# A fused FFT and two-layer kernel: weight preparation moved in the queues of the block-product stage

## What was changed

Five things are moved; the arithmetic of the kernel stays what it is.

1. Output weights: blocks 0 and 1 are loaded early and prepared in the last tiles of stage B; the others at quads given by a table `WO2_AT` (two blocks in quad 1, none in quads 0, 5 and 7). The raw blocks have other places in SBUF, two slots in place of three.
2. Input weights in pass 0: `turned_hi` goes from the end of quads 1 to 4 on ACT to a place before `round_of(g, q, 0)` of quads 2 to 5; `turned_lo` goes from the beginning of quads 2 to 5 on DVE (ahead of the copy `p5`) to their end (ahead of the last remainder of the quad, which stands at the head of the next).
3. Entry of stage C: the last `down_b` of stage B is cut in two halves, the second behind S3 and S4; both `evac_b` come later in ACT's and DVE's queues.
4. Turn from pass to pass: `HIS` and `LOS` are spread otherwise, POOL makes the rests of quad 7 before `back_lo(g, 0)`, and `evac_c(p-1, 0)` stands earlier on ACT and DVE.
5. End: the last four `back` go in the order 0, 1, 2, 3 and not 0, 1, 3, 2; DVE and not POOL makes the last three rests; half s = 1 is stored first, in two DMAs, then s = 0 in two.

```diff
-HIS = {2: (0,), 3: (1, 2), 4: (3, 4), 5: (5,), 6: (6,)}
-LOS = {3: (0,), 4: (1,), 5: (2, 3), 6: (4, 5), 7: (6,)}
+HIS = {2: (0,), 3: (1,), 4: (2,), 5: (3, 4), 6: (5, 6)}
+LOS = {3: (0,), 4: (1,), 5: (2,), 6: (3, 4), 7: (5, 6)}
+WO2_AT = {1: (2, 3), 2: (4,), 3: (5,), 4: (6,), 6: (7,)}
...
@@ SP: loads
+        def load_wo2(i):
+            if i >= 2:
+                sp.wait_ge(o2_lo, i - 1)
+            if i == 6:
+                sp.wait_ge(evens_v, G1)
+            sp.dma_start(raw_o(i), ...).then_inc(o2_in[i % 2], 16)
...
         load_w2(EARLY + 1)
+        load_wo2(0)
+        load_wo2(1)
         sp.wait_ge(bv, (PCH - 1) * T1)
...
-        for i in range(3):
-            load_wo2(i)
+        load_wo2(2)
+        load_wo2(3)
         spill(PCH - 1)
         sp.wait_ge(x_out, 16 * PCH)
         reload(1)
-        for i in range(3, QN):
-            load_wo2(i)
-            if i + 3 < QN:
-                load_w2(i + 3)
+        load_wo2(4)
+        load_wo2(5)
+        load_w2(6)
+        load_wo2(6)
+        load_w2(7)
+        load_wo2(7)
...
@@ POOL, last chunk of stage B
+            if f in (9, 11):
+                wo2_lo(f // 10)
...
@@ POOL, quad
+            late = () if last else LOS.get(q, ())
+            if q == QN - 1:
+                for j in late:
+                    split_lo(p + 1, j, 1 - s)
             back_lo(g, 0)
             if first:
-                pool.wait_ge(o2_hi, q + 1)
-                nc.gpsimd.tensor_tensor(wo2[q]..., stage_o..., ALU.subtract).then_inc(o2_lo, 1)
-            if not last:
-                for j in LOS.get(q, ()):
+                for i in WO2_AT.get(q, ()):
+                    wo2_lo(i)
+            if q < QN - 1:
+                for j in late:
                     split_lo(p + 1, j, 1 - s)
...
@@ POOL, end
-        for e in range(1, 4):
-            back_lo(G2 - 1, e)
...
@@ ACT, last chunk of stage B
+            if last and f in (7, 10):
+                wo2_hi(f // 10)
...
@@ ACT, quad
             if not new:
                 back_hi(g - 1, 3)
+            if first and 2 <= q <= QN - EARLY + 1:
+                if q == 2:
+                    act.wait_ge(a_lo, 2 * G1)
+                turned_hi(EARLY - 2 + q, w2b[q - 2][0][:, :])
             round_of(g, q, 0)
             sine(g, 0)
             if first:
-                if q == 0:
-                    evac_b(PCH - 1)
-                act.wait_ge(o2_in[q % 3], 16 * (q // 3) + 16)
-                nc.scalar.activation(wo2[q]..., stage_o..., ACT.Copy).then_inc(o2_hi, 1)
+                for i in WO2_AT.get(q, ()):
+                    wo2_hi(i)
             back_hi(g, 0)
             round_of(g, q, 1)
             round_of(g, q, 2)
+            if new:
+                evac_b(PCH - 1)
+            if not first and q == 0:
+                evac_c(p - 1, 0)
             sine(g, 1)
             round_of(g, q, 3)
             sine(g, 2)
-            if not first and q == 0:
-                evac_c(p - 1, 0)
             back_hi(g, 1)
-            if first and 1 <= q <= QN - EARLY:
-                if q == 1:
-                    act.wait_ge(a_lo, 2 * G1)
-                turned_hi(EARLY - 1 + q, w2b[q - 1][0][:, :])
...
@@ DVE, quad
                 value(g - 1, q - 1, 3)
-            if first and 2 <= q <= QN - EARLY + 1:
-                turned_lo(EARLY - 2 + q, w2b[q - 2][0][:, :], w2b[q - 2][1][:, :])
...
             remainder(g, q, 0)
-            if new:
-                evac_b(PCH - 1)
...
             value(g, q, 0)
+            if new:
+                evac_b(PCH - 1)
...
             remainder(g, q, 2)
-            value(g, q, 1)
             if not first and q == 0:
                 evac_c(p - 1, 0)
+            value(g, q, 1)
             value(g, q, 2)
+            if first and 2 <= q <= QN - EARLY + 1:
+                turned_lo(EARLY - 2 + q, w2b[q - 2][0][:, :], w2b[q - 2][1][:, :])
...
@@ DVE, end
         remainder(G2 - 1, QN - 1, 3)
+        dve.wait_ge(g_lo, 4 * G2 - 3)
+        back_lo(G2 - 1, 1)
+        back_lo(G2 - 1, 2)
         value(G2 - 1, QN - 1, 3)
+        back_lo(G2 - 1, 3)
...
@@ PE, quad and end
             if new:
-                down_b(G1 - 1, T1 - 1, False, PCH - 1)
+                down_b(G1 - 1, T1 - 1, False, PCH - 1, (0,))
             pe.wait_ge(v_p5, g + 1)
             product(bank_of(q, CHAIN), q, S3, T3_, s, False).then_inc(m_u3, 1)
             product(bank_of(q, C12), q, S4, B22, s, False).then_inc(m_12, 1)
             old(3)
+            if new:
+                down_b(G1 - 1, T1 - 1, False, PCH - 1, (1,))
...
-        for e in (0, 1, 3, 2):
+        for e in range(4):
             back(PCH - 1, QN - 1, e, False)
```

More of the change, by code:

```diff
@@ L292, in _ @@
         store(PCH - 2, 1)
-        store(PCH - 1, 0)
-        for h, done in enumerate((y2_a, y2_d)):
-            sp.wait_ge(done, 2 * PCH)
-            sp.dma_start(outs[:, h, (TCH - 1) * NC:TCH * NC], yo[:, 1, h, :]).then_inc(y_out[1], 16)
-        sp.wait_ge(y_out[0], 16 * PCH)
-        sp.wait_ge(y_out[1], 16 * PCH + 16)
+        for n, s in enumerate((1, 0)):
+            for h, done in enumerate((y2_a, y2_d)):
+                sp.wait_ge(done, 2 * PCH - 1 + n)
+                sp.dma_start(outs[:, h, (TCH - 2 + s) * NC:(TCH - 1 + s) * NC], yo[:, s, h, :]).then_inc(y_out[s], 16)
+        for s in range(2):
+            sp.wait_ge(y_out[s], 16 * PCH + 16)
     @block.gpsimd
@@ L648, in _ @@
         back_hi(G2 - 1, 3)
-        for s in range(2):
-            act.wait_ge(outs2, 4 * G2 - 1 + s)
+        for n, s in enumerate((1, 0)):
+            act.wait_ge(outs2, 4 * G2 - 1 + n)
             act.wait_ge(y_out[s], 16 * (PCH - 1))
@@ L892, in _ @@
         remainder(G2 - 1, QN - 1, 3)
+        dve.wait_ge(g_lo, 4 * G2 - 3)
+        back_lo(G2 - 1, 1)
+        back_lo(G2 - 1, 2)
         value(G2 - 1, QN - 1, 3)
[L894 to L895 removed]
+        back_lo(G2 - 1, 3)
+        for n, s in enumerate((1, 0)):
+            dve.wait_ge(outs2, 4 * G2 - 1 + n)
             dve.wait_ge(y_out[s], 16 * (PCH - 1))
@@ L1042, in hidden_b, with down_b @@
                 group(bank, [(w_hi_[:, w], x_hi_[:, cols]), (w_hi_[:, w], x_lo_[:, cols]), (w_lo_[:, w], x_hi_[:, cols])], done)
-        def down_b(g, f, first_chunk, c):
+        def down_b(g, f, first_chunk, c, sides=(0, 1)):
             if first_chunk and f % (T1 // NO) == 0:
@@ L1049, in down_b @@
                 pe.wait_ge(nyq_cp, 4)
-            for s in range(2):
+            for s in sides:
                 pe.wait_ge(a_lo, 2 * g + s + 1)
@@ L1059, in down_b @@
                     last = nc.tensor.matmul(YB[s][h][:, 0:NC], wo[:, f // (T1 // NO), 1, f % (T1 // NO), w], hi, start=False, stop=f == T1 - 1)
-            last.then_inc(outs1, 1)
+            if sides[-1] == 1:
+                last.then_inc(outs1, 1)
         def tile_b(c, f, first):
```

27 lines of the change are left out of this document (13 added, 14 removed).

## The program it belongs to

```python
def _attn_ref(x):                       # x: 2 x 3008 x 256
    X = np.fft.fft(x, axis=1)
    X = np.fft.fft(X, axis=2)
    return X.real.astype(np.float32)

def _moe_ref(x, w_gate, w_val, w_out):  # 6016 tokens, 256 -> 1536 -> 256
    gate = 1.0 / (1.0 + np.exp(-(x @ w_gate)))
    val = x @ w_val
    return (gate * val @ w_out).astype(np.float32)

def _moe2_ref(x, w_in, w_out):          # 6016 tokens, 256 -> 2048 -> 256
    h = x @ w_in
    g = h * np.cos(h)
    return (g @ w_out).astype(np.float32)
```

## Baseline

| | us |
|---|---|
| median of 3 timed runs | 1003.18 (1002.08 to 1003.59) |
| the profiled execution, its own time | 1001.93 |
| its span, first to last instruction | 1000.1 |
| PE busy | 962.1 (96%) |
| DVE / POOL / ACT busy | 770.7 (77%) / 638.9 (64%) / 600.0 (60%) |
| mean granted TensorE clock | 0.994 of full |

### Its profile

The page is one execution under the profiler, slowest core; times in us unless marked ns, Lnnn a source line. Parts: engine busy times, 40 slices in busy tenths (PEclk is TensorE's granted clock), DMA queues, the critical chain, the costliest instruction groups (busy, mean ns, idle before and its releaser), DMA issues.

```text
span 1000.1 us, 14683 instructions
## 1 busy us (share of the span) xinstructions
PE 962.1 (96%) x4204; PEld 781.3 (78%) x4204; DVE 770.7 (77%) x1184; ACT 600.0 (60%) x1077; POOL 638.9 (64%) x494
## 2 busy tenths in 40 slices
PE   8799999999999999999888999999999999999997
PEld 6577888888888888778666778878878887887885
DVE  4779989989889899998677666666666667666664
ACT  5555544544444435455667667667667776776765
POOL 3006877776877777788466756756656675674544
PEclk9999999999999999999999999999999999999999
DMA  9741001010000010200210110020011011001001
GB/s 373 259 105 49 16 11 42 11 41 0 10 41 0 10 52 10 83 0 32 93 54 11 42 42 1 1 83 1 1 42 42 1 41 42 0 0 41 0 0 41
DMA packets 19778, 43.18 MB, mean 43 GB/s; under 512 B 7306, under 2 KB 14098, under 8 KB 18962
## 3 DMA queue, kind: packets, MB, share of 16 engines
q1 hardware_dynamic: 18292, 35.63, 10.2%
q0 software_dynamic: 1440, 7.02, 1.9%
...
## 4 chain that ended last, share of the span: by engine, by line
issue 19%; POOL 18%; PE 15%; DVE 3%; ACT 2%; POOLq 1%; DVEq 0%; ACTq 0%
POOL gl L355 13%; PE bank L1082 5%; PE bank L1025 2%; POOL tq L384 2%; POOL x2b L327 2%; PE bank L1100 2%; PE bank L1102 2%; PE bank L1101 2%; POOL x2a L327 2%; PE bank L1058 1%; PE bank L1059 1%; PE bank L1057 1%; DVE rem L831 1%; DVE gv L839 1%; ACT sn L587 1%
## 5 line engine op out<-in xcount | busy, mean ns | idle before, releaser
L355 POOL TENSOR_TENSOR gl<-gv,gh 128x502 fp32r<-128x502 f32 x192 | 246.3, 1293 | 199.3 <-ACT gh L595 199.3
L341 POOL TENSOR_TENSOR al<-act_,ah 128x502 fp32r<-128x502 f32 x144 | 188.7, 1331 | 7.4 <-ACT ah L515 7.4
L336 POOL TENSOR_TENSOR act_<-gate,val 128x502 f32<-128x502 f32 x72 | 115.1, 1599 | 115.0 <-DVE val L760 115.0
L839 DVE TENSOR_TENSOR gv<-sn,bank 128x502 f32<-128x502 f32 x192 | 129.7, 676 | 61.7 <-ACT sn L587 60.0
L831 DVE SCALAR_TENSOR_TENSOR rem<-rnd,bank 128x502 f32<-128x502 int32 x192 | 125.5, 673 | 54.7 <-ACT rnd L580 54.4
L595 ACT ACTIVATE gh<-gv 128x502 fp32r<-128x502 f32 x192 | 118.6, 618 | 79.5 <-DVE gv L839 79.5
L587 ACT ACTIVATE sn<-rem 128x502 f32<-128x502 f32 x192 | 118.9, 619 | 68.5 <-DVE rem L831 68.5
L1100 PE MATMUL bank<-gh,wo 128*128 128x502 f32 x384 | 151.8, 395 | 7.5 <-ACT yo L601 2.9
L515 ACT ACTIVATE ah<-act_ 128x502 fp32r<-128x502 f32 x144 | 89.4, 625 | 110.1 <-PE bank L1059 44.9
L1102 PE MATMUL bank<-gh,wo 128*128 128x502 f32 x384 | 150.1, 391 | 0.0
L1101 PE MATMUL bank<-gl,wo 128*128 128x502 f32 x384 | 150.0, 391 | 0.0
...
## 6 DMA issues: line engine op xcount, KB each, us to landing
...
```

The costliest lines, as they stand in the source:

```text
L341: nc.gpsimd.tensor_tensor(al[:, f % 2, s, :], act_[:, s, :], ah[:, f % 2, s, :].bitcast(F32), ALU.subtract).then_inc(a_lo, 1)
L355: nc.gpsimd.tensor_tensor(gl[:, e, :], gv[:, e, :], gh[:, e, :].bitcast(F32), ALU.subtract).then_inc(g_lo, 1)
L839: nc.vector.tensor_tensor(gv[:, e, :], sn[:, e % 2, :], bank_of(q, (C11, C12, C22, CHAIN)[e]), ALU.mult).then_inc(gvs, 1)
```

## Timing with the edit

| us | before | after |
|---|---|---|
| median of 4 timed runs | 1003.04 (1002.08 to 1003.59) | 991.15 (989.17 to 992.84) |
| profiled execution, its own time | 1001.93 | 991.85 |
| its span | 1000.1 | 990.0 |
| PE / DVE busy | 962.1 / 770.7 | 957.6 / 773.8 |

What follows compares the result with a forecast made beforehand. PE was taken as the bound, so gains lay only in its holes. Terms 3.5 + 2.2 + 2.5 + 4.7 + 1.6 = 14.5 off the 1000.1 us span gave 985.6, then 987.4, predicted as 988; range 982 to 994.

Steps and rivals of the forecast that it cites:

- third piece: From S3 of quad 4 to S3 of quad 1 of pass 1: 57.6 us before, 55.1 forecast, gain 2.5.
- Entry: Start of stage C: first `back` waits for ACT's `evac_b` instead of POOL's output block rest; gain 2.2 us, between 0 and 4.5.
- Quads 1 to 4: Pass 0: copy leaves the chain, rest stays; quad 1 takes 11.0 us, later ones 12.5 instead of 13.19; gain 3.5.
- Quad 5: Pass 0, from quad 5 to 6: rest but no sums on the chain, between 10.8 and 12.5 us, taken as 11.2.
- POOL first: Pass 0, four quads: POOL holds up DVE's rest, 1.1 us later each, 4.3 more, 992.5; chance 0.2.
- Turns: Four later pass turns: 1.43 us lost at each, 0.25 left; gain 4.7 us, at least 0, at most 5.7.
- The first turn's wait of 1.54: Pass 0 to 1: PE's 1.54 us wait for POOL's last data rest goes, as two are made ahead of `back_lo(g, 0)`.
- End: Last quad: DVE's faster rests and the new order let the last 18 matmuls run without a gap; gain 1.6 us.
- The clock rival: Pass 0: short holes keep PE at the lower clock, 19.8 us a quad instead of 12.5, up to about 1039; chance 0.03.
- The collision goes: Pass 0: POOL's `gl` shifts until sums and rest meet it nowhere; 984 us, 982 with best entry; chance 0.12.
- The turns keep their wait: Pass turns: `evac_c` before the sine delays `gv` and `v` as much as it saves `back`; gain 1, 992 us; chance 0.12.

Runs made afterwards that it cites:

- experiment 2: Changed kernel with one output block prepared per quad of pass 0 and none in stage B, as before the change: 992.02 us, ratio 0.9881 to before.
- experiment 5: Changed kernel with `down_b` in one piece before S3 and both `evac_b` at their old places: 991.25 us, ratio 0.9889 to before.
- Experiment 1: Changed kernel with copy and rest of the input weights (`turned_hi`, `turned_lo`) at their old places: 994.33 us, ratio 0.9909 to before.
- experiment 7: Changed kernel with only the weights' rest of quad 5, pass 0, moved on DVE behind the first `gv`: 990.72 us, ratio 0.9857 to before.
- experiment 3: Changed kernel with old `HIS`/`LOS` spread, POOL's quad 7 rests behind `back_lo`, and `evac_c(p-1, 0)` at its old places: 994.90 us, ratio 0.9914 to before.
- Experiment 9: Changed kernel with DVE's `evac_c(p-1, 1)` moved between the last remainder and last `gv` of quad 0: 988.19 us, ratio 0.9838 to before.
- experiment 6: Changed kernel with both the output blocks and the turns as before the change: 998.15 us, ratio 0.9953 to before.
- experiment 8: Changed kernel with all four sums of a weight block behind the first `gv` of quads 1 to 4: 989.74 us, ratio 0.9852 to before.
- experiment 10: Changed kernel with one DVE weight item per pass 0 gap, sums of blocks 4 and 5 in stage B, DVE's `evac_c` moved: 983.32 us, ratio 0.9788 to before.
- experiment 4: Changed kernel with the old end (order of `back`, last three rests on POOL, s = 0 stored first): 992.77 us, ratio 0.9888 to before.

## Review

### Why the prediction was right, and where its terms were off

It was right in sign, in the mechanism of the entry, of quads 1 to 4 and of the end, and in half of that of the turns; it was wrong in quad 5. 991.15 lies 3.15 above the forecast. The five terms missed 3.1 together (11.4 for 14.5): 1.6 in the third piece, 1.1 in the turns, 0.4 at the end. That the two figures agree so closely is partly luck, since the profiled start of stage B, 1.31 later, and the spread of the runs enter the second one too.

- **Entry** (2.2, measured 2.19). The step that ACT's `evac_b` becomes the new wait held, 12.54 behind A11 where I had 12.46. Experiments 2 and 5 show its two parts. The clock's dip is avoided, as expected of a hole of 1.4.
- **Quads 1 to 4** (11.0 and three times 12.5, measured 11.16, 12.40, 12.44 and 12.44; up to quad 4 3.5 gained, measured 3.44). The steps held one by one: the copy leaves the chain, 0.3 comes back (third `rem` 6.01 behind S3 where I had 5.97, S1 8.10 where I had 8.06), the rest stays on it, the sum still collides. Experiment 1 gives 13.18 without the move. That the rest's 1.1 was the term left over is shown by experiment 7, which takes it out and gets a quad of 10.59.
- **Quad 5** (11.2, measured 12.49). This is the term that was most off: 1.3 of the 1.6 by which the third piece fell short. I gave *POOL first* one chance for all four quads; it came true in exactly one. Both engines follow the `gv` two before the rest: in quad 3 DVE's rest starts 1.36 behind it and POOL's `gl` 1.40. In quad 5, without the sums, the next `gv` has to wait 0.31 for ACT's sine (543.95), and the two distances are 1.58 and 1.54: 0.04 ahead has become 0.04 behind. This is read from the rows; no experiment takes that wait away by itself. Experiments 2 and 3, in which POOL's `gl` comes late there, have 11.63 and 11.46, near the forecast. I should have priced the near-tie quad by quad.
- **Turns** (4.7, measured 3.60; and 0.4 of the third piece). The A11 half held: no wait is left. The `back` half was mis-sized. I left 0.25 of each turn, but the next wait was the other half of the same `evac_c`, on DVE in quad 1. I had looked only at ACT's. Experiment 9 removes it and gives 0.55 to 0.58 at each of the five turns.
- **The first turn's wait of 1.54** goes, as forecast, but I had credited it to the two rests made ahead of `back_lo`. The output block taken out of quad 7 does most of it as well: in experiment 3, with the rests back, 0.31 is left, and only with both back (experiment 6) 1.55.
- **End** (1.6, measured 1.24). I expected the last 18 matmuls without a gap, behind a hole as long as the 1.22 of the earlier trace rows; my start of e = 1 had it in. So it came: a hole of 1.26 for DVE's `gl`, then all 18 in a row. They take 4.36 us, where I had 4.2, and the last one ends 1.41 earlier than before, measured from the last S3. From there to the end of the span it is 4.2 and not 4.0, which was to be unchanged.
- **The clock rival's price** was also off: its 7.3 us a quad use up the 14.5 with two quads, not two and a half. Nothing hangs on it here.

Of the rivals, *POOL first* held in one quad of four. The Trainium skill ("SBUF — State Buffer", "SBUF: two separate sides") has a shared pair of ports that goes whole to whichever of the two starts first. Six rests here bear this out: 1.08 or 1.09 where DVE's row is ahead by 0.03 to 0.04 (quads 2 to 4 after), 2.19 or 2.20 where POOL's is ahead by 0.04 (quad 5 after, quads 2 and 5 in experiment 8). The other kernels have 24 more such near-ties, and none is otherwise. *The collision goes* did not happen by itself; experiment 10 brings it about. *The turns keep their wait* held for about 0.6 of a turn's 1.5, though through the other half of `evac_c` and not as I had described it (the last S3 and that of quad 1 of pass 1 are 38 quads apart: at 10.25, 389.5 of 395.65 before and of 392.05 after). *The clock* did not fall at all: 1.00 over pass 0.

What stays open: why the first tile of stage B starts anywhere between 72.97 and 77.96 us. Stage A is the same code in all. The same scatter may well be in the timed runs, which no trace shows. The intervals are in any case about 2 us wide on each side, which is why the differences of experiments 2, 4, 5 and 7 rest on the traces, one execution each. Open too is which step saves the entry's last 0.4.
